# Attention over channels and two gated MLPs: a new order of the last score tiles, and weight casts moved within the opening

## The diff under test

The stream opens with chunks of 1, 2, 2, 2, 2 tiles for 1, 2, 2, 4, and ten of its last tiles are held for six. Of a held tile the wide products come first. Then follow the rest of half 0, with the sums of q's squares inside it (two products for each half before, now one), and the rest of half 1, with the exponentials' transposition inside it. GpSimd makes seven of the eight remainders of w_in, from when the sums of q's squares are ready; before, VectorE made four in the stream and GpSimd four after q's scales. ScalarE makes q's diagonal and the bias of the exponential, which VectorE made. The Silu table is loaded behind the last exponential. In the opening block, each cast of 512 columns stands between a tile's factor and its rounding, and w_out's come last.

```diff
-    FIRST = [1, 2, 2, CH]
-    FINAL = [CH, 2]
+    FIRST = [1, 2, 2, 2, 2]
+    FINAL = [CH, CH, 2]
-    FILLERS = (3, 3, 4, 3)
+    FILLERS = (3, 3, 2)
-    WIN_FROM = 2
+    WIN_AT = len(FIRST) + 1
...
-    IN_EARLY = IN_PIECES // 2
-    win_pieces = {len(FIRST) + WIN_FROM + n: [n] for n in range(LOOPED - WIN_FROM)}
+    IN_POOL = IN_PIECES - 1
+    win_pieces = {WIN_AT + n: n for n in range(IN_PIECES)}
...
 GpSimd
-            pool.wait_ge(q_diag_ready, CT)
-            for n in range(IN_EARLY, IN_PIECES):
+            pool.wait_ge(totals_ready, 1)
+            for n in range(IN_POOL):
...
 ScalarE
+                if c:
+                    nc.scalar.activation(parts[part][:, 0:n, QH, :], q_raw[slot][:, 0:n, :],
+                                         ACT.Copy).then_inc(q_hi_ready, 1)
...
+            for m in range(CT):
+                nc.scalar.activation(q_diag[:, m, :], ident[:, :], ACT.Copy,
+                                     scale=inv_q[:, m:m + 1]).then_inc(q_diag_ready, 1)
             load_table(ACT.Exp, 1)
...
+                act.wait_ge(row_max_ready, m + 1)
+                nc.scalar.activation(exp_bias[:, m:m + 1], row_max[:, m:m + 1], ACT.Copy,
+                                     scale=minus_inv_k[:, m:m + 1]).then_inc(bias_ready, 1)
...
+                if m == CT - 1:
+                    load_table(ACT.Silu, 2)
...
-                if w in (0, 2):
-                    mid_rows(w // 2)
-                elif w in (4, 5):
+                if w < 4:
+                    mid_rows(w)
+                elif w < 4 + CT:
                     opening_vt(w - 4)
...
-            opening_casts = {0: [(mid_rows, 2)], 2: [(mid_rows, 3)]}
-            for n, t in enumerate((1, 3, 4, 5, 6, 7, 8, 9, 10, 11, 11, 12)):
-                opening_casts.setdefault(t, []).append((gate_val_piece, n))
-            opening_casts[FT1 - AHEAD - 1].append((wout_rows, 0))
+            opening_casts = iter([(mid_rows, n) for n in range(4, F1 * CT // PIECE)] +
+                                 [(gate_val_piece, n) for n in range(2 * F2 * CT // PIECE)] +
+                                 [(wout_rows, n) for n in range(F2 * CT // PIECE)])
+
+            def next_cast(opening):
+                if opening:
+                    cast, n = next(opening_casts, (None, 0))
+                    if cast:
+                        cast(n)
...
                 nc.scalar.activation(factor[:, 0:w], H[bank_of(b)][:, 0:w], ACT.Relu,
                                      scale=1.0 / 6.0, bias=0.5).then_inc(factor_ready, 1)
+                next_cast(opening)
                 round_tile(i, t, w, slot, slot_free)
...
 VectorE
+                if c == 0:
+                    dve.wait_ge(q_loaded[slot], 16)
+                    step(nc.vector.tensor_copy(parts[part][:, 0:n, QH, :], q_raw[slot][:, 0:n, :]))
+                    after()
...
-                if 0 <= c - (len(FIRST) + LOOPED - IN_EARLY) < IN_EARLY:
-                    win_remainder(c - (len(FIRST) + LOOPED - IN_EARLY))
...
+            row_maximum(0)
+            exponentials(0)
+            row_maximum(1)
+            dve.wait_ge(win_hi_ready, IN_PIECES)
...
+            exponentials(1)
...
 TensorE
+            def rest(m, tiles, done):
+                for c, t in tiles:
+                    last = score_rest(c, t, m, done and (c, t) == tiles[-1])
+                if done:
+                    last.then_inc(score_done, 1)
...
+            tiles = [(c, t) for c in held for t in range(chunk_tokens[c])]
+            rest(0, tiles[0:CH], False)
...
+            for m in range(CT):
+                last = nc.tensor.matmul(Q_SQ[:, 2 * m:2 * m + 2], totals[:, 0, P * m:P * (m + 1)],
+                                        ones[:, 0:2], start=True, stop=True)
+            last.then_inc(q_sq_ready, 1)
+            rest(0, tiles[CH:], True)
+            rest(1, tiles[0:2], False)
+            pe.wait_ge(q_diag_ready, CT)
             pe.wait_ge(high_copied, CT)
+            nc.tensor.matmul(Q_ROW[:, 0:C], ones[:, :],
+                             q_diag[:, :, :].rearrange("p m c -> p (m c)"),
+                             start=True, stop=True).then_inc(q_row_ready, 1)
+            rest(1, tiles[2:len(tiles) - 3], False)
             pe.wait_ge(v_loaded, VDMA)
             transpose_rows(0)
             transpose_e(0)
-            transpose_rows(1)
+            rest(1, tiles[len(tiles) - 3:], True)
...
                 if w == 1:
+                    transpose_rows(1)
+                elif w == 2:
                     transpose_e(1)
-                elif w == 3:
-                    pe.wait_ge(e_lo_ready, CT)
```

More of the change, by code:

```diff
@@ L101, in attention_mlp_mlp @@
     IN_ORDER = [t * (F1 // PIECE) + n for n in range(F1 // PIECE) for t in range(CT)]
-    IN_EARLY = IN_PIECES // 2
-    win_pieces = {len(FIRST) + WIN_FROM + n: [n] for n in range(LOOPED - WIN_FROM)}
-    for n in range(LOOPED - WIN_FROM, IN_PIECES):
-        win_pieces[len(FIRST) + n].append(n)
-    assert IN_PIECES == LOOPED and F1 % PIECE == 0
+    IN_POOL = IN_PIECES - 1
+    win_pieces = {WIN_AT + n: n for n in range(IN_PIECES)}
+    assert WIN_AT + IN_PIECES < CHUNKS
+    assert F1 % PIECE == 0
     q_v = q[0].rearrange("(p t) c -> p t c", p=P)
@@ L138, in attention_mlp_mlp @@
         exp_bias = sb("exp_bias", [P, CT])
+        minus_inv_k = sb("minus_inv_k", [P, CT])
         table = sb("table", [P, 1])
@@ L188, in attention_mlp_mlp @@
         Q_ROW, Q_SQ = A[0], Y[0]
-        ET = [Y[m][:, 0:C].rearrange("p (j c) -> p j c", j=CT) for m in range(CT)]
+        ET = [bank[:, 0:C].rearrange("p (j c) -> p j c", j=CT) for bank in (Y[0], A[0])]
         EFF = [*X2, *Y]
@@ L208, in attention_mlp_mlp @@
         win_lo_ready = sem("win_lo_ready")
-        win_lo_late = sem("win_lo_late")
+        win_lo_last = sem("win_lo_last")
         mid_hi_ready = sem("mid_hi_ready")
@@ L234, in attention_mlp_mlp @@
         bias_ready = sem("bias_ready")
+        row_max_ready = sem("row_max_ready")
+        inv_q_ready = sem("inv_q_ready")
+        inv_k_ready = sem("inv_k_ready")
+        pair_cut = sem("pair_cut")
         exp_ready = sem("exp_ready")
@@ L299, in _ @@
                 t0 += n
-                for piece in win_pieces.get(c, ()):
+                if c in win_pieces:
+                    piece = win_pieces[c]
                     col = PIECE * IN_ORDER[piece]
@@ L304, in _ @@
                         .then_inc(win_loaded[piece], 16)
+            sp.dma_start(tau_t[:, :], tau.partition_broadcast(P)).then_inc(tau_loaded, 16)
             def load_v(src):
@@ L384, in _ @@
                                    win_hi[:, cols].bitcast(F32), ALU.subtract)\
-                    .then_inc(win_lo_late, 1)
-            for n in range(4):
+                    .then_inc(win_lo_ready, 1)
+            for n in range(F1 * CT // PIECE):
                 pool.wait_ge(mid_hi_ready, n + 1)
-                lo_pieces(flat(mid_raw), flat(mid_hi), flat(mid_lo), n * (F1 * CT // PIECE // 4),
-                          F1 * CT // PIECE // 4)
+                lo_pieces(flat(mid_raw), flat(mid_hi), flat(mid_lo), n, 1)
             half = F2 * CT // PIECE
@@ L396, in _ @@
             for n in range(FT2 // rows):
-                pool.wait_ge(wout_hi_ready, n * rows // 4 + 1)
+                pool.wait_ge(wout_hi_ready, n + 1)
                 rs = slice(rows * n, rows * (n + 1))
@@ L409, in _ @@
                 t0 += n
-            act.dma_start(tau_t[:, :], tau.partition_broadcast(P)).then_inc(tau_loaded, 16)
             def chunk(c, n):
@@ L439, in _ @@
                 chunk(c, n)
-                for piece in win_pieces.get(c, ()):
-                    win_piece(piece)
+                if c in win_pieces:
+                    win_piece(win_pieces[c])
             act.wait_ge(consts_ready, 1)
             load_table(ACT.Sqrt, 0)
-            act.wait_ge(q_sq_ready, 1)
-            nc.scalar.activation(q_norms[:, :], Q_SQ[:, 0:2 * CT].rearrange(
-                "p (m x) -> p x m", x=2)[:, 0], ACT.Sqrt).then_inc(q_norms_ready, 1)
             act.wait_ge(k_sq_ready, 1)
@@ L454, in _ @@
             nc.scalar.activation(score[:, 1, :], S_HIGH[1], ACT.Copy).then_inc(high_copied, 1)
+            act.wait_ge(q_sq_ready, 1)
+            nc.scalar.activation(q_norms[:, :], Q_SQ[:, 0:2 * CT].rearrange(
+                "p (m x) -> p x m", x=2)[:, 0], ACT.Sqrt).then_inc(q_norms_ready, 1)
+            act.wait_ge(consts_ready, 6)
+            act.wait_ge(inv_q_ready, 1)
+            for m in range(CT):
+                nc.scalar.activation(q_diag[:, m, :], ident[:, :], ACT.Copy,
+                                     scale=inv_q[:, m:m + 1]).then_inc(q_diag_ready, 1)
             load_table(ACT.Exp, 1)
@@ L475, in opening_vt @@
                 nc.scalar.activation(vt_hi[:, m, :], VT[m][:, :], ACT.Copy).then_inc(vt_hi_ready, 1)
+            ROWS = PIECE // C
             def mid_rows(n):
-                act.wait_ge(mid_loaded[n], 16)
```

(113 more changed lines are left out.)

6 lines of the change are left out of this document (4 added, 2 removed).

## The program it belongs to

```python
# q, k, v: (1, 6016, 256); w_in (256, 2048); moe w_out (2048, 256); gate, val (256, 1536); w_out (1536, 256)
qn = q / (norm(q, axis=1) + 1e-6);  kn = k / (norm(k, axis=1) + 1e-6)   # norms over the tokens
s = kn.T @ qn / tau                                                     # 256 x 256
a = exp(s - s.max(-1));  a /= a.sum(-1) + 1e-9
x = v @ a
h = x @ w_in;  x = (h * clip(h + 3, 0, 6) / 6) @ moe_w_out
g = x @ w_gate;  out = (silu(g) * (x @ w_val)) @ moe2_w_out
```

## The kernel as it stood

| | us |
|---|---|
| median of 3 runs | 1168.47 (1167.32 to 1169.81) |
| profiled execution | 1167.69 |
| its span in the trace | 1165.9 |
| TensorE (PE) busy | 1157.2 (99%) |
| VectorE (DVE) busy | 572.9 (49%) |
| ScalarE (ACT) busy | 495.9 (43%) |
| GpSimd (POOL) busy | 41.1 (4%) |

### Profiler output for the unedited kernel

One profiled execution on the slowest core, in us unless ns is written; L12 is line 12 of the kernel. 1 busy time (PEld: TensorE's weight loads), 2 busy tenths in 40 slices (PEclk: granted clock), 3 DMA queues, 4 the chain that ended last, 5 costly groups with the idle time before them and its releaser, 6 DMA issues.

```text
span 1165.9 us, 14454 instructions
## 1 busy us (share of the span) xinstructions
PE 1157.2 (99%) x5294; PEld 971.6 (83%) x5294; DVE 572.9 (49%) x847; ACT 495.9 (43%) x814; POOL 41.1 (4%) x40
## 2 busy tenths in 40 slices
PE   9999999999999999999999999999999999999998
PEld 8887888888888888888888888888888888888998
DVE  8956445435535535535534543543553553553443
ACT  8766434434424433523433433442443442343342
POOL 0127100000000000000000000000000000000000
PEclk9999999999999999999999999999999999999999
DMA  9830001001001001000000000000100100000000
GB/s 356 304 107 19 1 12 25 1 1 36 0 0 36 0 0 36 0 0 18 18 0 18 18 0 14 22 0 0 36 0 0 31 0 0 18 1 1 19 1 14
DMA packets 57721, 33.90 MB, mean 29 GB/s; under 512 B 48480, under 2 KB 52832, under 8 KB 57696
## 3 DMA queue, kind: packets, MB, share of 16 engines
q1 hardware_dynamic: 56464, 32.97, 9.0%
q10 hardware_dynamic: 1232, 0.59, 0.2%
HBM read 27.39 MB, written 6.16 MB: 29 GB/s over the span
## 4 chain that ended last, share of the span: by engine, by line
PE 94%; DVE 2%; ACT 2%; DMA 1%; issue 1%; SPq 0%; DVEq 0%
PE ps L926 53%; PE pair L960 20%; PE y L960 16%; PE ps L807 2%; DVE act_full L732 1%; PE ps L813 1%; PE ps L815 1%; ACT act_hi L532 1%; DMA k_raw<-in_k 1%; ACT factor L518 1%; PE pair L904 0%; PE y L904 0%; DVE act_lo L721 0%; DVE vt_lo L685 0%; ACT val_hi L507 0%
## 5 line engine op out<-in xcount | busy, mean ns | idle before, releaser
L532 ACT ACTIVATE act_hi<-act_full 128x512 fp32r<-128x512 f32 (+1 forms) x336 | 209.4, 623 | 360.9 <-DVE act_full L741 206.4
L721 DVE TENSOR_TENSOR act_lo<-act_full,act_hi 128x512 fp32r<-128x512 f32 (+1 forms) x336 | 230.9, 687 | 233.2 <-ACT act_hi L532 233.2
L741 DVE TENSOR_TENSOR act_full<-factor,ps 128x512 f32<-128x512 f32 (+1 forms) x144 | 97.4, 676 | 227.0 <-PE ps L926 224.8
L732 DVE SCALAR_TENSOR_TENSOR act_full<-factor,ps 128x512 f32<-128x512 f32 (+1 forms) x192 | 129.4, 674 | 106.0 <-ACT factor L518 104.9
L518 ACT ACTIVATE factor<-ps 128x512 f32<-128x512 f32 (+1 forms) x192 | 112.9, 588 | 135.5 <-PE ps L926 135.5
L926 PE MATMUL ps<-vt_hi,eff_hi 128*128 128x512 f32 (+1 forms) x384 | 147.8, 385 | 0.4 <-ACT vt_hi L460 0.4
L926 PE MATMUL ps<-vt_lo,eff_hi 128*128 128x512 f32 (+1 forms) x384 | 146.1, 385 | 1.6 <-DVE vt_lo L685 1.6
L926 PE MATMUL ps<-vt_hi,eff_lo 128*128 128x512 f32 (+1 forms) x384 | 147.7, 385 | 0.0
L960 PE MATMUL pair<-act_hi,mid_hi 128*128 128x512 f32 (+1 forms) x380 | 146.5, 386 | 0.4 <-DVE act_lo L721 0.4
L960 PE MATMUL pair<-act_hi,mid_lo 128*128 128x512 f32 (+1 forms) x380 | 146.3, 385 | 0.0
L524 ACT ACTIVATE factor<-ps 128x512 f32<-128x512 f32 (+1 forms) x144 | 84.6, 588 | 141.0 <-PE ps L926 139.8
(11 more groups left out here) (133 smaller groups left out, 1313.9 us busy)
## 6 DMA issues: line engine op xcount, KB each, us to landing
v_nat<-in_v SPq DMA_DIRECT2D x44, 128.0 KB, 2.5
out<-y_nat SPq DMA_DIRECT2D x44, 128.0 KB, 2.1
k_raw<-in_k SPq DMA_DIRECT2D x10, 512.0 KB, 7.9
q_raw<-in_q SPq DMA_DIRECT2D x10, 512.0 KB, 8.9
win_raw<-in_moe_w_in SPq DMA_DIRECT2D x8, 256.0 KB, 9.0
mid_raw<-in_moe_w_out SPq DMA_DIRECT2D x4, 512.0 KB, 8.5
gate_raw<-in_moe_w_gate SPq DMA_DIRECT2D x2, 768.0 KB, 4.8
val_raw<-in_moe_w_val SPq DMA_DIRECT2D x2, 768.0 KB, 6.2
```

Source lines behind the costliest of these rows:

```text
L532: nc.scalar.activation(act_hi[:, slot, 0:w], act_full[t % 2][:, 0:w], ACT.Copy)\
L721: nc.vector.tensor_tensor(act_lo[:, slot, 0:w], act_full[t % 2][:, 0:w], act_hi[:, slot, 0:w].bitcast(F32), ALU.subtract)\
L732: nc.vector.scalar_tensor_tensor(act_full[t % 2][:, 0:w], factor[:, 0:w], 1.0, H[bank_of(b)][:, 0:w], ALU.min, ALU.mult)\
L741: nc.vector.tensor_tensor(act_full[t % 2][:, 0:w], factor[:, 0:w], H[bank_of(b + 1)][:, 0:w], ALU.mult)\
```

## A guess before measuring

TensorE was taken to bound the kernel, busy 1157.2 of 1165.9 us, so only gains before the loop count: 1.1 + 0.5 + 0.4 + 1.8 - 0.2 = 3.6 us. Forecast 1164.9 us, range 1162.3 to 1166.9 us.

## On the chip

Run time stayed within half a per cent, down by 0.41%.

| | before | after |
|---|---|---|
| median, us | 1169.75 (5 runs, 1167.32 to 1169.88) | 1163.91 (5 runs, 1163.61 to 1165.31) |
| profiled execution's span, us | 1165.9 | 1162.1 |
| TensorE busy, us | 1157.2 | 1153.3 |

The ratio is 0.9959, with a 95% interval of 0.9948 to 0.9971: faster by 0.41%.

The account below looks back on a forecast made before the run.

Parts of the forecast that it names:

- the start: Before the loop, first chunks: two chunks of two tiles halve VectorE's passes and drop 0.67 us of filler; 1.1 us gained.
- the middle: Exponentials and q's squares, before w_in's products: 0.5 us from a hidden wait plus 0.4 us from fewer products.
- the opening block: First MLP's end: casts between factor and rounding, w_out later, remove nearly all TensorE waits for v; 1.8 us gained.
- two waits for the parts of v: Opening block: TensorE waits 0.4 and 1.6 us for v's cast and remainders; nearly all should go.
- a late ScalarE: Opening block: ScalarE runs late under weight casts, a w_out cast of 1.03 us standing ahead of v's cast.
- a slow VectorE: Opening block: VectorE's remainders of v come last in the chain, 3.32 us for two; GpSimd may still slow its passes.
- the wait of 0.8 us for the exponentials: Middle: wide products first and half 1 around the exponentials hide TensorE's wait but for some 0.3 us; 0.5 us gained.
- the sums of q's squares: Middle: four products for eight, half of 0.95 us; 0.4 us gained.
- enough ahead: Middle: GpSimd's seven w_in remainders take about 8.8 us from when the sums are ready, ahead of the products reading them.
- strongest way to the other side: GpSimd beside VectorE's score chain stretches small passes three or four times over, w_in's products wait; it ends at 1170.9 us.
- new waits at w_in's products: The Silu table moves into the products of w_in; 0.2 us taken off for new waits there.

## Looking back

### Why the prediction was right in its time and wrong in its parts

The measured 1163.91 us lies 1.0 us from the forecast 1164.9, and within its range. That is in good part luck: in the traces the start gave 0.8 us more than forecast, the middle 1.8 less and the opening block 1.5 more.

**The main cause is in the opening block.** The new placing of the weight casts alone, in the kernel before, took 1164.33 us where that kernel took 1168.82: the ratio (0.9958) is that of the whole change (0.9959). A gain at the start and a loss in the middle make up the rest of the change and nearly cancel. The prediction gave the casts 1.8 us. In the trace they are worth 3.3 us, 48.97 down to 45.63 us between the first product with v and the first with the gate weights. The term was mis-sized for three reasons, of which the first is by far the largest in the trace.

- It counted only two waits for the parts of v, 0.4 and 1.6 us in the profile before, at the end of the first MLP. TensorE lost more there: between the last product with the first MLP's second weight and the first with gate 4.72 us passed before, and 1.81 us after. The 1.81 us are eight products at their usual 0.227 us each, so 2.9 us were lost before, 2.0 of them in the listed waits. The rest lies around the waits: a product there no longer overlaps the one ahead of it, and the first behind a wait took 0.50 us for 0.39.
- It left out 0.8 us between 73 and 113 us. ScalarE stood idle for 13.7 us there, waiting for VectorE between factor and rounding, and had the casts on top. TensorE lost time twice, at 89.9 us (a wait of 0.23 us) and at 92.9; with the casts in these gaps it does not. Ahead of this stretch the new casts cost 0.3 us: the first product with the first MLP's second weight waits 0.50 us for 0.17, also in the kernel with the casts alone. So 2.9 + 0.8 - 0.3 makes the 3.3 us (within rounding).
- It did not see that this gap at the end of the first MLP can also cost TensorE's clock. In one trace with the old casts, that of the kernel with nothing but tau's load moved, the granted clock fell behind the gap to 0.50 of full speed (1.2 GHz) between 117 and 119 us, and that execution took 1168.4 us where six others of the same kernel took 1166.1 to 1166.6. The old kernel's executions spread from 1167.2 to 1171.1 us, those of the kernel with the casts alone from 1163.7 to 1164.4. Of 29 executions of the old kernel, 12 show a mean granted clock of 0.998 or less; of the 12 executions of the two kernels whose gap here was shortened and nothing else (the casts alone, and GpSimd's w_out remainders held back) none does. That fits the medians' moving by more than the traces (4.5 for 3.3 us, 3.5 for 2.0). That the clock fell at this gap in each of the slower ones is likely, but only single executions have a trace.

**Why the gap was so long.** The prediction named both a late ScalarE and a slow VectorE, "3.32 us for two". The second is the larger part. With GpSimd's w_out remainders held back and ScalarE as before, VectorE's two passes took 1.29 us, TensorE got from the last product with the first MLP's second weight to gate in 2.0 us less, and the kernel took 1165.33 us for 1168.82. So 2.0 of the 2.9 us won at this place are due to GpSimd. The remaining 0.9 us, with TensorE's wait of 0.4 us for the cast of v in it, fits ScalarE's lateness, which no run took away alone. The change wins both since w_out's casts, and so GpSimd's passes over them, come only after this point.

**The first chunks: the gain was there, but for another reason.** The prediction put 1.1 us at the start, for chunks of two tiles and fewer fillers. With these put back, in a kernel after the change whose GpSimd begins later so that no wait disturbs the clock, the time was 1162.63 us against 1162.52: they are worth little, 0.1 us by this pair. What also moved the start is a line of the change that the diff above leaves out and the prediction did not price: the load of tau, 0.5 KB on 128 partitions, left the head of the stream for its end. Moving that load alone in the kernel before took the median from 1168.23 to 1166.49 us, and the tenth tile from 18.18 to 17.46 us in the traces. The lead at the tenth tile was 1.85 us in all. The traces divide it roughly: the tile came at 17.62, 18.18 and 18.40 us in three kernels with the old start, at 17.46 with tau's load moved alone, at 16.90 and 16.97 with all of the new start but the chunks and fillers, and at 16.33 and 16.76 with these too. So the chunks gave 0.2 to 0.6 us at this tile. The step between, some 0.5 us, would be the new handling of the first chunk (VectorE rounds its q, and TensorE starts without the remainder of q), which no run took by itself. The same start varies by up to 0.8 us from trace to trace.

**The middle: forecast to give 0.9 us, it cost 0.9.** Both steps that the prediction named did happen: the wait of 0.8 us for the exponentials went, and the sums of q's squares took 0.50 us for 0.95. But a wait of 1.9 us for q's diagonal came. The step that failed is the one that sent GpSimd's seven remainders of w_in out "from the time the sums are ready, enough ahead" as free of cost. Their length was right (8.7 us for 8.8), and TensorE did not wait for them. But they run in the very stretch where VectorE makes the scales of k and q, and held two of its two-column passes so that they took 1.01 and 0.92 us instead of about 0.2. With GpSimd begun 2 us later and nothing else changed, the wait went and the kernel took 1162.52 us, 1.4 less than the change; the middle then gave 0.8 us in the trace, which is the forecast. The prediction had this mechanism as its strongest way to the other side, from a pass of one column that took 1.27 us, but took it as a chance and not as a term. It was there in the profile before, and belonged in the sum. The wait can cost twice: in the trace of the change with the old chunks put back, the clock behind it fell to 0.58 as the mean of 3 us, and that kernel's executions spread from 1163.9 to 1166.4 us. Of the change's own five executions one took 1165.31 us, with a mean granted clock of 0.998; the other four took 1163.6 to 1163.9.

**What GpSimd holds.** A GpSimd pass of two SBUF inputs took 1.25 us here. The small VectorE passes that it held ended 0.04 to 0.07 us behind an end of a GpSimd pass: three scalar passes over 128x2 columns (0.38, 1.01 and 0.92 us for 0.17, 0.17 and 0.23 with GpSimd idle), and, before the change, the one-column pass with two SBUF inputs:

```profile
53.17 5.00 POOL L383 TENSOR_TENSOR win_lo<-win_raw,win_hi 128x512 fp32r<-128x512 f32 x4 [50.81 <-DVE q_diag L655]
...
54.45 1.27 DVE L673 SCALAR_TENSOR_TENSOR exp_bias<-row_max,inv_k 128x1 f32<-128x1 f32 x1
```

The second of the four GpSimd passes ends at 55.67 us, this one at 55.72. The two remainders of v, also with two SBUF inputs, took 1.61 and 1.78 us before the change; the last ended at 117.29 us, 0.55 us behind GpSimd's last pass, so most of its own 0.65 us still lay ahead when GpSimd was done:

```profile
L685 DVE TENSOR_TENSOR vt_lo<-v_t,vt_hi x2: 1606/1691/1776, 114.0 to 115.5; 128x512 fp32r<-128x512 f32 x2
```

Not held was the reciprocal over 128x2 (0.17 us at 49.42, in the midst of a GpSimd pass), nor were passes that read PSUM (0.42 us at 56.03, likewise). The Trainium skill bears on this in "SBUF — State Buffer", section "Who interferes with whom": a VectorE instruction with two SBUF inputs contends with a GpSimd instruction that reads SBUF, one in a mode that uses both ports contends with GpSimd too, and whichever is issued second waits until the first is done. The traces of this case agree for the passes with two SBUF inputs. That the two-column passes, with one SBUF input, were in such a mode is not shown here; they too were held, 1.01 us against 0.17 for one and the same pass.

By terms, with the lead of TensorE in the trace of the change: start 1.1 forecast, 1.85 at the tenth tile; middle 0.9 forecast, -0.9 (0.98 left where TensorE begins w_in's third piece); new waits at w_in's products -0.2 forecast, -0.1 (0.90 left at the first product with v); opening block 1.8 forecast, 3.3. Together this is the lead of 4.24 us at the first product with gate, where the prediction summed to 3.6.

### What to carry to other kernels

When a pass of VectorE takes twice its usual time or more, look in the timeline for the end of a GpSimd pass ahead of its end, by no more than the pass's usual length; if there is one, suspect that the pass waited, and try moving GpSimd's work by some us first: here one changed wait gave 1.4 us. Put a helper engine's work where the other engine has no short chain, and casts where their engine would stand waiting anyway. And price each line of the diff: here moving a load of 0.5 KB was worth more than the new chunks (0.7 us at the tenth tile and 1.7 us of the median, against 0.1 us).

### What the runs showed of the hardware that was not expected

- While a load of 0.5 KB onto 128 partitions was under way (6.7 us from issue to landing), the whole DMA traffic fell to 105 and 158 GB/s for two us, where the same kernel with this load moved behind the stream had 354 and 395. The load took 6.5 us there too.
- VectorE's passes over two columns took 1.01 and 0.92 us beside GpSimd's passes, 0.17 and 0.23 us with GpSimd idle.
- TensorE's granted clock fell to half behind waits of about 2 us in one trace and stayed full in another with the same waits (at 117 us: 1.00 in the kernel before's trace, 0.50 in the one with tau's load moved; behind the wait for q's diagonal: 1.00 in the change's trace, 0.58 with the old chunks). Beside its own length such a gap seems to cost about 1.8 us more in some executions (the two groups of the kernel with tau's load moved, 1166.1 to 1166.6 and 1167.7 to 1168.4 us); in how many the clock fell just there is not shown.
